# First expert found from the first half's counts, its splits dealt out anew between three engines, and group numbers computed earlier

## The chip, the core and the metric

The kernel runs on one core of one Trainium2 chip. The metric is the device time of the whole program in microseconds (us), lower is better. The engines are TensorE (PE: matmuls; PEld: its weight loads), VectorE (DVE), ScalarE (ACT), GpSimd (POOL) and SyncE (SP, which here only issues transfers).
## What is computed

Three stages in a row on 3072 tokens of 384 channels: a recurrent attention, a mixture of experts with soft slots (8 experts, 4 slots each), and a routed mixture of experts. The change lies in the last one:

```python
def _moe2_ref(x, w_skip, w_gate, w1, w2):
    do_compute = x @ w_skip > 0
    out = x.copy()
    xc = x[do_compute]
    logits = xc @ w_gate
    e_idx = np.argmax(logits, axis=1)
    probs = softmax(logits)                     # over the 8 experts
    gate_w = probs[np.arange(len(xc)), e_idx]
    y = np.zeros_like(xc)
    for e in range(8):
        mask = e_idx == e
        if not mask.any(): continue
        y[mask] = gate_w[mask, None] * (np.maximum(xc[mask] @ w1[e], 0) @ w2[e])
    out[do_compute] = xc + y
```

Tokens of one expert are not gathered. The 24 tiles of 128 tokens (TILES) make 6 groups of 4 tiles (GT = 4, GROUPS = 6), and an expert is computed for each whole group in which any token chose it; the gate of the others is zero. With the inputs used here one expert is found, in all 6 groups.

## The kernel before

The program is written out engine by engine, with semaphores between them. The attention and the soft experts end at about 165 us. What follows is called the hand-over here, and after it the loop over the groups.

**Routing.** TensorE forms the routing logits of the 24 tiles, 12 to a half (RT = 12). VectorE turns each half into a one-hot mask `routed` (the loop at L862 to L873, eight small instructions a half). `count(h)` (L1493 to L1496) is a matmul that sums a half's mask to counts per tile and expert. VectorE then works through a chain of small linked instructions (L881 to L902) on both halves' counts: which experts occur (`exp_any`), the first of them (`first_expert`, semaphore `first_known`), the last (`past_expert`, semaphore `flags`), and for each group and expert the number of the next group with work (`next_group`) and whether there is one (`left_flag`, semaphore `left_ready`).

**First outputs.** `first_output(u)` (L1473) computes the soft mixture's output of tile u into one of four PSUM banks, u % 4. A take, `take_x2(u)` (L876 on VectorE, L1095 on ScalarE), copies it to `x2`; tile u + 4 waits for the take of tile u. Tiles 15, 17, 20 and 22 are VectorE's, the other 20 ScalarE's. In between, `keep_warm` issues matmuls whose result nobody uses. When all are taken, SyncE stores all 4608 KB of `x2` (L555).

**The first expert's head.** `slot_hidden(q)` forms a quarter of g = w1 applied to the soft outputs (4 quarters), which ScalarE copies rounded (`high_of_g`) and VectorE completes with the rest (`low_of_g`). Quarter 0 of w1 and of w2 is loaded ahead for all experts (`w1q`, `w2q`); the other three (`w1e`, `w2e`) are loaded by SyncE when `first_known` is set (L543, L545). Each quarter of w2 is split likewise into `w2_hi` (ScalarE, L1093) and `w2_lo` (VectorE, L913).

**The group loop.** For f from 0 to 7, `hidden(f)` (L1541, one matmul) gives a block of 512 tokens, ScalarE's `high_of_h(f)` (L1108) and VectorE's `low_of_h(f)` (L917) split it into `h_hi` and `h_lo`, and `second(f)` (L1530 to L1532, 12 matmuls) multiplies it with w2. `hidden(f + 2)` is issued right behind `second(f)`. At the group's end VectorE adds gate times y to `x2` (L965, four instructions) and SyncE stores four tiles (L562). Each engine runs the loop `routed_work` (L387) on registers of its own. `go_on` (L407) loads two numbers, `left_flag` (L383) and `next_group` (L380), for the next group. `loop_registers` (L412) loads the first values before the loop, and needs `flags` and `left_ready`. VectorE runs `go_on` at the start of a group:

```python
            def group(e, g, ng, ne):
                go_on(dve, g_at, more, e, g)
                for f in range(3, FT):
                    low_of_h(f, ng)
```

The steps f = 0, 1 and 2 of a group are issued ahead of it, on every engine.

Of the kernel before, what the change touches and what calls it, by code (L numbers as in the profile page):

```python
# [21 lines left out]
def build(nc, rT, kT, r_nat, k_nat, v_nat, w_col, u_row, phi, w1a, w2a, w_skip, w_gate, w1b, w2b, out):  # L22
# [18 lines left out]
    GT = 4  # L41
# [11 lines left out]
    U_COUNT, U_FIRST, U_HIDDEN, U_QUARTER, U_EXP = 10, 16, 20, 22, 10  # L53
    RL_REP, KEEP = 12, 8
    U_EARLY, RL_EARLY, RL_EVERY = 5, 10, 3
    RT = TILES // 2
    assert C == P and B == GE == REP == P // SLOTS and HALVES == 2
# [130 lines left out]
    exp_sum = sb("exp_sum", [1, E])  # L188
    exp_rank = sb("exp_rank", [1, E])
    first_rank = sb("first_rank", [1, 1])  # L190
    upto = sb("upto", [1, GROUPS])
# [49 lines left out]
    with ExitStack() as ctx:  # L241
        def sem(name):
# [42 lines left out]
        rl_done, left_ready, first_known = sem("rl_done"), sem("left_ready"), sem("first_known")  # L285
        w1e_in, w2e_in = [sem(f"w1e_in{n}") for n in range(2)], [sem(f"w2e_in{n}") for n in range(2)]
        gate_sum, gate_ready, exp_flagged = sem("gate_sum"), sem("gate_ready"), sem("exp_flagged")
        w1q_in, w2q_in, exp_known, upto_set = (
            sem("w1q_in"), sem("w2q_in"), sem("exp_known"), sem("upto_set"))
# [4 lines left out]
        stored, finished = sem("stored"), sem("finished")  # L294
# [9 lines left out]
        def by_scalar(u):  # L304

            return u not in (15, 17, 20, 22)
# [78 lines left out]
        def routed_work(eng, expert, group, first, past, g_at, more):  # L385

            ne, ng = eng.alloc_register("experts_done"), eng.alloc_register("groups_done")  # L387
            here, following = eng.alloc_register("group_here"), eng.alloc_register("following_expert")
            eng.reg_mov(ne, 1)
            eng.reg_mov(ng, 0)  # L390
            with eng.Fori(first, past) as e:
                with eng.Fori(0, GROUPS):
                    with eng.If(eng.snap(more) > 0):
                        eng.reg_mov(here, g_at)
                        group(e, eng.snap(here, min_val=0, max_val=GROUPS - 1), eng.snap(ng), eng.snap(ne))
                        eng.reg_add(ng, ng, 1)
                eng.wait_ge(exp_flagged, 1)
                with when_any(eng, exp_flag[0:1, bass.ds(e + 1, 1)]):
                    eng.reg_mov(following, e + 1)
                    e_next = eng.snap(following, min_val=0, max_val=E - 1)  # L400
# [11 lines left out]
        def loop_registers(eng, e_first, ahead=lambda: None):  # L412

            eng.wait_ge(flags, 1)
            past = load_past_expert(eng)
            ahead()
            eng.wait_ge(left_ready, 1)
            g_at, more = eng.alloc_register("group_at"), eng.alloc_register("more_groups")
# [1210 lines left out]
```

## Time and profile before

| | before |
|---|---|
| time, median of 3 runs | 303.61 us (303.21 to 307.46) |
| the profiled execution, device time | 303.3 us |
| its span in the profile | 301.5 us |
| PE busy | 290.6 us, 96% |
| DVE busy | 182.5 us, 61% |
| ACT busy | 85.8 us, 28% |
| POOL busy | 63.9 us, 21% |
| granted TensorE clock, mean over the span | 0.998 |

A line of the timeline reads: start in us, duration, engine, line of the kernel, operation, output<-inputs, shape, xcount of instructions merged into the line, and in brackets the idle time of the engine just before with what ended it. "issue" is time in which the engine waited for nothing that the profile shows. In lines of groups, three numbers with strokes are the minimum, median and maximum duration in ns. Matmul records overlap: in a dense stream a new 128x384 matmul starts every 0.17 us, though each record is 0.33 us long.

### The profile page before, as it was taken

How to read it: one execution, taken by the hardware profiler on the slowest of the kernel's cores; microseconds unless marked ns; L12 is line 12 of the kernel's file. 1: busy time of each engine (PE TensorE's matmuls, PEld its weight loads, DVE VectorE, ACT ScalarE, POOL GpSimd, SP SyncE). 2: the span in 40 equal slices, each digit the busy share in tenths (PEclk: the TensorE clock that was granted, in tenths of full speed). 3: DMA queues.
4: the chain of work that ended last, by engine and by line, in shares of the span. 5: the costliest groups of instructions: out<-in, count | busy, mean ns of one | idle time of the engine just before them, and what ended most of it. 6: DMA issues, size and time to landing. Idle time of an engine off the chain costs nothing.

```text
span 301.5 us, 8498 instructions
## 1 busy us (share of the span) xinstructions
PE 290.6 (96%) x3074; PEld 241.3 (80%) x3075; DVE 182.5 (61%) x422; ACT 85.8 (28%) x181; POOL 63.9 (21%) x103
## 2 busy tenths in 40 slices
PE   7998999999999999999899999999999999999994
PEld 7977788787878887643446878899999999999994
DVE  4699979888798897447532786243262432534323
ACT  1122223132322223513221775231322313223120
POOL 1497545555546320200000010000000000000000
PEclk9999999999999999999999999999999999999999
DMA  6999898888869969999999569902020020200202
GB/s 172 273 252 284 261 280 233 255 251 258 232 207 297 269 202 400 400 430 421 426 354 364 182 228 380 335 3 104 0 104 0 0 104 0 104 0 0 104 0 104
DMA packets 31311, 62.37 MB, mean 207 GB/s; under 512 B 4912, under 2 KB 22960, under 8 KB 30256
## 3 DMA queue, kind: packets, MB, share of 16 engines
q1 hardware_dynamic: 27824, 56.70, 56.5%
q10 hardware_dynamic: 3456, 5.25, 6.3%
q8 instruction: 21, 0.34, 0.5%
q14 instruction: 10, 0.08, 0.1%
HBM read 52.49 MB, written 9.44 MB: 205 GB/s over the span
## 4 chain that ended last, share of the span: by engine, by line
PE 82%; DVE 5%; DMA 5%; SPq 3%; issue 2%; DVEq 1%; ACT 1%; ACTq 0%
PE ps L1530 11%; PE ps L1531 10%; PE ps L1532 10%; PE ps L1257 8%; PE ps L1199 7%; PE ps L1280 4%; PE ps L1219 4%; PE ps L1408 4%; PE ps L1427 4%; PE ps L1541 3%; PE ps L1288 3%; DMA w2e<-w2b 3%; PE ps L1269 3%; PE ps L1233 2%; DMA raw<-rT 2%
## 5 line engine op out<-in xcount | busy, mean ns | idle before, releaser
L917 DVE SCALAR_TENSOR_TENSOR h_lo<-ps,h_hi 128x512 fp32r<-128x512 f32 x48 | 32.7, 690 | 65.7 <-ACT h_hi L1108 63.1
L1530 PE MATMUL ps<-w_hi,h_hi 128*128 128x384 f32 x192 | 65.3, 340 | 1.4 <-DVE h_lo L917 0.6
L1531 PE MATMUL ps<-w_lo,h_hi 128*128 128x384 f32 x192 | 64.5, 336 | 0.0
L1532 PE MATMUL ps<-w_hi,h_lo 128*128 128x384 f32 x192 | 64.3, 335 | 0.0
L1108 ACT ACTIVATE h_hi<-ps 128x512 fp32r<-128x512 f32 x48 | 28.2, 599 | 81.0 <-PE ps L1541 75.0
L608 POOL TENSOR_TENSOR kt<-raw,dec_k 128x512 f32<-128x512 f32 x23 | 36.3, 1580 | 38.7 <-PE ps L1199 25.2
L1530 PEld LDWEIGHTS ps<-w_hi,h_hi 128*128 128x128 f32 x192 | 36.0, 188 | 5.4 <-issue 3.4
L1531 PEld LDWEIGHTS ps<-w_lo,h_hi 128*128 128x128 f32 x192 | 36.0, 188 | 1.2
L1532 PEld LDWEIGHTS ps<-w_hi,h_lo 128*128 128x128 f32 x192 | 36.0, 188 | 0.0
L738 DVE TENSOR_TENSOR at<-ps,mask 128x1024 f32<-128x1024 f32 x24 | 29.2, 1218 | 1.2 <-PE ps L1199 1.2
L992 ACT ACTIVATE xt<-ps 128x384 f32<-128x384 f32 x24 | 11.7, 491 | 61.3 <-PE ps L1288 43.3
L1199 PE MATMUL ps<-rt,kt 48*128 48x128 f32 x384 | 27.9, 285 | 0.5 <-POOL kt L608 0.5
L1199 PEld LDWEIGHTS ps<-rt,kt 48*128 48x128 f32 x384 | 23.3, 187 | 4.6 <-issue 3.6
L1257 PE MATMUL ps<-at,vn 128*64 128x128 f32 x384 | 26.6, 279 | 0.0
L1257 PEld LDWEIGHTS ps<-at,vn 128*64 128x64 f32 x384 | 20.7, 136 | 4.9 <-issue 4.5
L600 POOL TENSOR_TENSOR ks<-kn,dec_n 128x384 f32<-128x384 f32 x20 | 22.0, 1100 | 12.0 <-PE ps L1269 10.9
L719 DVE TENSOR_TENSOR rt<-raw,dec_r 128x512 f32<-128x512 f32 x24 | 17.9, 745 | 2.3 <-DMA raw<-rT 2.1
L985 ACT ACTIVATE yt<-ps 128x512 f32<-128x512 f32 x24 | 14.3, 598 | 15.9 <-PE ps L1257 15.9
L741 DVE TENSOR_TENSOR rk<-raw 128x512 f32<-128x512 f32 x24 | 17.9, 744 | 0.3 <-PE ps L1233 0.3
L1541 PE MATMUL ps<-c,g 128*128 x48 | 17.3, 398 | 0.3 <-DVE g L907 0.3
L710 DVE TENSOR_TENSOR x<-x,ps 128x192 f32<-128x192 f32 x24 | 8.5, 354 | 12.6 <-PE ps L1280 12.4
L1280 PE MATMUL ps<-ident,yt 128*128 128x128 f32 x96 | 15.7, 286 | 0.0
(188 smaller groups left out, 376.3 us busy)
## 6 DMA issues: line engine op xcount, KB each, us to landing
w_first<-w1a SPq DMA_DIRECT2D x8, 768.0 KB, 7.4
w_first<-w2a SPq DMA_DIRECT2D x8, 768.0 KB, 7.1
a_slot<-w1a SPq DMA_DIRECT2D x4, 1536.0 KB, 15.0
x_slot<-w2a SPq DMA_DIRECT2D x3, 1536.0 KB, 13.8
out<-x SPq DMA_DIRECT2D x1, 4608.0 KB, 14.8
out<-x SPq DMA_DIRECT2D x24, 192.0 KB, 1.9
kn<-k_nat SPq DMA_DIRECT2D x20, 192.0 KB, 5.5
vn<-v_nat SPq DMA_DIRECT2D x20, 192.0 KB, 6.1
```

Of the source, the lines that this page charges most:

```text
L600: pool.tensor_tensor(ks[b % 2][:, :, 0:D], x_heads(kn[b][:]), dec_n[:, :, 0:D], ALU.mult).then_inc(ks_ready, 1)
L608: pool.tensor_tensor(kt[b % 2][:], k_raw[b], dec_k[:], ALU.mult).then_inc(kt_ready, 1)
L738: dve.tensor_tensor(at[i][:], scores.rearrange("p (h c) -> p h c", c=C), bcast(mask[:], 1, H), ALU.mult).then_inc(at_ready, 1)
L917: dve.scalar_tensor_tensor(out=h_lo[f % HB][:], in0=bank[4 + f % HB], scalar=0.0, in1=h_hi[f % HB][:].bitcast(F32), op0=ALU.max, op1=ALU.s ...
L1108: act.activation(h_hi[f % HB][:], bank[4 + f % HB], ACT.Relu).then_inc(hhi_ready, 1)
L1199: last = pe.matmul(scores[:, (h * PAIRS + q) * C:(h * PAIRS + q + 1) * C], kt[i][rows, q, :], rt[i][rows, q, :], start=True, stop=True, sk ...
L1257: last = pe.matmul(y_of(q, h), vn[b][:, v0:v0 + HALF], at[i][:, h * PAIRS + q, :], start=(q < 2 and not with_state), stop=True, skip_group ...
L1280: last = pe.transpose(bank[to][:, q * P:(q + 1) * P], yt[b % 2][:, q % 2, q // 2, :], ident[:])
L1530: pe.matmul(bank[t][:, 0:DM], hh, w2_hi[:, f, :], start=(f == 0), stop=False)
L1531: pe.matmul(bank[t][:, 0:DM], hh, w2_lo[:, f, :], start=False, stop=False)
L1532: last = pe.matmul(bank[t][:, 0:DM], hl, w2_hi[:, f, :], start=False, stop=(f == FT - 1))
L1541: pe.matmul(bank[4 + f % HB], g4[:, f * P:(f + 1) * P], c4[:, bass.ds(start, GN)], start=True, stop=True).then_inc(l1_done, 1)
```

## The change

- **First expert from half the counts.** VectorE's chain behind `count(0)` finds the first expert of the first half (`first_known`) and then the first group in which it occurs (`first_group`, semaphore `group_known`). Only then does it route the second half. `count(1)` moves behind `slot_hidden(0)` on TensorE.
- **The tables** of group numbers move: VectorE copies the second half's counts out of PSUM (`counts_ready`), GpSimd works on them, VectorE makes the six reductions `nxt` behind its last take, GpSimd makes the flags and `next_group` (`left_ready` 1 and 2), and `past_expert` is made between two splits. `loop_registers` needs `group_known` alone; the last expert (`all_known`) is read later, on TensorE between `slot_hidden(2)` and `slot_hidden(3)`, on the other engines ahead of the loop.
- **Splits and outputs.** `w2_hi` of quarter 0 is made by GpSimd (`first_split`), not by ScalarE. ScalarE's exponential of the routing moves behind the split of quarter 1. VectorE's tiles become 13, 17, 20 and 22. Tiles 10 to 15 are computed behind `count(1)`, 16 to 20 behind `start_group`, 21 to 23 behind `slot_hidden(1)`. `keep_warm(3, 7)` becomes `keep_warm(1, 7)`.
- **Group loop.** VectorE does `low_of_h(3)` and `low_of_h(4)` ahead of `go_on`, and behind it writes down the wait values, row numbers and gate positions of the group in registers, ahead of `low_of_h(5)`. SyncE writes down its tile numbers ahead of `go_on`.
- The loop over experts runs from 0 with an inner loop for the current expert; with one expert it still runs once.

```diff
+            pool.wait_ge(first_known, 1)
+            e_first = load_first_expert(pool)
+            pool.wait_ge(w2q_in, 16 * FQ)
+            pool.tensor_copy(w2_hi[:, 0:FQ], w2_rows(e_first, 0)).then_inc(first_split, 1)
...
+            route(0)
+            dve.wait_ge(count_done, 1)
+            dve.wait_ge(upto_set, 1)
+            front = slice(0, HG)
+            link(dve.tensor_reduce(pair_any[:, front], bank[5][0:1, 0:RT * E].rearrange("p (g t e) -> p g e t", g=HG, t=GT), AX, ALU.max))
+            link(dve.scalar_tensor_tensor(out=pair_any[:, front], in0=pair_any[:, front], scalar=0.5, in1=bcast(upto[:, front], 2, E),
+                                          op0=ALU.is_gt, op1=ALU.mult))
+            link(dve.tensor_reduce(near[:], pair_any[:, front].rearrange("p g e -> p e g"), AX, ALU.max))
+            link(dve.scalar_tensor_tensor(out=exp_rank[:], in0=near[:], scalar=0.5, in1=rank[:], op0=ALU.is_gt, op1=ALU.mult))
+            link(dve.tensor_reduce(first_rank[:], exp_rank[:], AX, ALU.min))
+            dve.tensor_scalar(first_expert[:], first_rank[:], -1.0, float(E), ALU.min, ALU.add).then_inc(first_known, 1)
...                                     # seven more small instructions: opened, closed, first_group
+            route(1)
...
+            e_first = load_first_expert(dve)
+            dve.wait_ge(count_done, 2)
+            dve.tensor_copy(counts[:].rearrange("p g t e -> p (g t e)"), bank[5][0:1, RT * E:2 * RT * E]).then_inc(counts_ready, 1)
+            low_of_g(0)
             take_x2(by_vector[0])
-            low_of_g(0)
-            take_x2(by_vector[1])
-            e_first = load_first_expert(dve)
+            dve.wait_ge(first_split, 1)
             low_of_w2(0, e_first)
             low_of_h(0, 0)
...
+            g_at, more = loop_registers(dve)
+            rest_of_expert(e_first, 0, 0, last_expert)
             dve.wait_ge(gate_sum, 4)
             dve.reciprocal(rs1[:], rs1[:]).then_inc(gate_sum, 1)
-            past, g_at, more = loop_registers(dve, e_first)
-            rest_of_expert(e_first, 0, 0)
+            past = all_known(dve)
...
             def group(e, g, ng, ne):
+                low_of_h(3, ng)
+                low_of_h(4, ng)
                 go_on(dve, g_at, more, e, g)
-                for f in range(3, FT):
+                stored_then = dve.snap(ng * (16 * GT) + 16)
+                whole = [dve.snap(ng * GT + (t + 1 + GT)) for t in range(GT)]
+                row_at = [dve.snap((g * GT + t) * DM, min_val=0, max_val=(TILES - 1) * DM) for t in range(GT)]
+                gate_at = [dve.snap((g * GT + t) * E + e, min_val=0, max_val=TILES * E - 1) for t in range(GT)]
+                for f in range(5, FT):
                     low_of_h(f, ng)
...                                     # ScalarE
+            take_outputs(0, U_COUNT)
             act.wait_ge(first_known, 1)
             e_first = load_first_expert(act)
+            act.sem_inc(w2hi_ready, 1)
             high_of_g(0)
+            take_outputs(U_COUNT, U_HIDDEN)
             high_of_h(0, 0)
+            take_outputs(U_HIDDEN, U_HIDDEN + 1)
             high_of_h(1, 0)
+            take_outputs(U_HIDDEN + 1, TILES)
+            g_at, more = loop_registers(act)
...                                     # TensorE
-            keep_warm(3, 7)
+            keep_warm(1, 7)
...
             slot_hidden(0, e_first)
-            past, g_at, more = loop_registers(pe, e_first, outputs_ahead)
+            g_at, more = loop_registers(pe)
             start = start_of(g_at)
-            first_output(U_HIDDEN - 1)
+            count(1)
+            for u in range(U_COUNT, U_HIDDEN):
+                first_output(u)
             pe.wait_ge(g4_ready, 1)
+            pe.wait_ge(counts_ready, 1)
             start_group(start, 0)
```

## Rows read from the trace of the kernel before

**Rows 1.** Busy time by stretch, all engines: hand-over, and one whole group
```profile
core 0: us, PE busy (x) PEld busy (x) DVE busy (x) ACT busy (x) POOL busy (x), PEclk, DMA share, GB/s
...
169.20:185.90 16.70, 15.49 (x80) 12.39 (x79) 12.19 (x41) 12.22 (x28) 1.90 (x6) 1.00 0.65 226
...
205.93:224.85 18.92, 18.84 (x104) 18.02 (x105) 7.54 (x12) 4.68 (x8) 0.00 (x0) 1.00 0.12 43
```

**Rows 2.** Chain in order of time, 172 to 191 us: start, us, what
```profile
172.00 0.36 DVE exp_sum L883
...
173.07 0.15 DVE first_expert L888
...
174.21 0.40 SPq L543
...
175.91 8.42 DMA w2e<-w2b
...
187.77 1.00 DVEq L383
...
189.20 1.02 DVEq L380
```

**Rows 3.** Timeline of TensorE in the hand-over and the first group
```profile
169.19 0.33 PE L1495 MATMUL ps<-routed,ones_col 128*1 128x96 f32 x2
...
171.64 0.33 PE L1495 MATMUL ps<-routed,ones_col 128*1 128x96 f32 x2
...
174.84 1.56 PE L1508 MATMUL ps<-w1q,so_t 128*128 x6 [0.17 <-issue]
...
177.48 0.73 PE L1541 MATMUL ps<-c,g 128*128 x2 [0.28 <-DVE g L907]
...
180.26 0.41 PE L1530 MATMUL ps<-w_hi,h_hi 128*128 128x384 f32 x1
...
185.90 0.43 PE L1530 MATMUL ps<-w_hi,h_hi 128*128 128x384 f32 x1 [0.47 <-issue]
...
190.41 0.40 PE L1541 MATMUL ps<-c,g 128*128 x1
191.40 0.44 PE L1530 MATMUL ps<-w_hi,h_hi 128*128 128x384 f32 x1 [0.60 <-DVE h_lo L917]
```

**Rows 4.** Timeline of VectorE: first and last instruction of the second half's routing
```profile
169.30 0.26 DVE L866 TENSOR_REDUCE rc<-ps 128x12 f32<-128x96 f32 x1 [0.18 <-PE ps L1483]
...
170.92 0.26 DVE L873 TENSOR_TENSOR routed<-rb,rc 128x96 f32<-128x96 f32 x1
```

**Rows 5.** Timeline of ScalarE in the hand-over: four takes, and the first w2 split
```profile
173.02 1.62 ACT L1097 ACTIVATE x<-ps 128x384 f32<-128x384 f32 x4
...
177.08 0.85 ACT L1093 ACTIVATE w_hi<-w2q 128x768 fp32r x1
```

**Rows 6.** A VectorE line by its instructions, then GpSimd and VectorE timelines
```profile
L741 DVE TENSOR_TENSOR rk<-raw x24: 673/682/1592, 11.6 to 119.3; 128x512 f32<-128x512 f32 x24
...
23.22 1.28 POOL L608 TENSOR_TENSOR kt<-raw,dec_k 128x512 f32<-128x512 f32 x1
...
23.45 1.59 DVE L741 TENSOR_TENSOR rk<-raw 128x512 f32<-128x512 f32 x1
```

**Rows 7.** Sequencer instructions by line, over all six groups
```profile
L383 DVEq TENSOR_LOAD <-left_flag x6: 302/304/1004, 187.8 to 283.2; - x6
...
L965 DVEq FUSED_REGOPS  x48: 46/112/198, 202.1 to 297.9; - x48
...
L561 SPq ALU_OP  x18: 37/37/55, 203.8 to 299.0; - x18
```

**Rows 8.** Timelines of VectorE and TensorE in the second group
```profile
211.57 0.69 DVE L917 SCALAR_TENSOR_TENSOR h_lo<-ps,h_hi 128x512 fp32r<-128x512 f32 x1 [1.63 <-ACT h_hi L1108]
...
213.89 0.69 DVE L917 SCALAR_TENSOR_TENSOR h_lo<-ps,h_hi 128x512 fp32r<-128x512 f32 x1 [1.63 <-ACT h_hi L1108]
...
215.30 0.34 PE L1530 MATMUL ps<-w_hi,h_hi 128*128 128x384 f32 x1
```

More of the change, by code:

```diff
@@ L187, in build @@
     exp_any = sb("exp_any", [1, E])
-    exp_sum = sb("exp_sum", [1, E])
+    near = sb("near", [1, E])
     exp_rank = sb("exp_rank", [1, E])
     first_rank = sb("first_rank", [1, 1])
+    opened, closed = sb("opened", [1, E]), sb("closed", [1, E])
+    last_near = sb("last_near", [1, 1])
+    first_group = sb("first_group", [1, 1], I32)
+    counts = sb("counts", [1, HG, GT, E])
     upto = sb("upto", [1, GROUPS])
@@ L304, in by_scalar @@
         def by_scalar(u):
-            return u not in (15, 17, 20, 22)
+            return u not in (13, 17, 20, 22)
         n_scalar = sum(by_scalar(u) for u in range(TILES))
@@ L383, in load_left, with routed_work @@
             return eng.value_load(left_flag[0:1, bass.ds(g * E + e, 1)], min_val=0, max_val=1)
-        def routed_work(eng, expert, group, first, past, g_at, more):
+        def routed_work(eng, expert, group, e_first, past, g_at, more):
             ne, ng = eng.alloc_register("experts_done"), eng.alloc_register("groups_done")
-            here, following = eng.alloc_register("group_here"), eng.alloc_register("following_expert")
+            here, current = eng.alloc_register("group_here"), eng.alloc_register("current_expert")
             eng.reg_mov(ne, 1)
             eng.reg_mov(ng, 0)
-            with eng.Fori(first, past) as e:
+            eng.reg_mov(current, e_first)
+            eng.wait_ge(left_ready, 2)
+            with eng.Fori(0, past + 1) as e:
                 with eng.Fori(0, GROUPS):
@@ L558, in group @@
                 waits = [fixed(GT * ng + GT + t + 1) for t in range(GT)]
+                tiles = [sp.snap(g * GT + t, min_val=0, max_val=TILES - 1) for t in range(GT)]
                 go_on(sp, g_at, more, e, g)
@@ L568, in _ @@
             store_rows()
-            past, g_at, more = loop_registers(sp, e_first)
+            g_at, more = loop_registers(sp)
+            past = all_known(sp)
             ng = routed_work(sp, expert, group, e_first, past, g_at, more)
@@ L859, in _, with route @@
             low_of_c(5)
-            for h in range(2):
+            def route(h):
                 tiles = slice(h * RT, (h + 1) * RT)
@@ L1113, in rest_of_expert @@
                 high_of_w2(1, e)
+                between()
                 high_of_g(2, ne)
@@ L1500, in _ @@
                 first_output(u)
-            count(1)
-            for u in range(U_COUNT, U_FIRST):
-                first_output(u)
             def slot_hidden(q, e):
@@ L1545, in start_group, with rest_of_expert @@
                 hidden(1, start, ng)
-            def rest_of_expert(e, ne, ng, start, free=None):
+            def rest_of_expert(e, ne, ng, start, free=None, ahead=lambda: None):
                 second(0, ng, ne, free)
@@ L1550, in rest_of_expert @@
                 slot_hidden(2, e)
+                known = ahead()
                 pe.wait_ge(g4_ready, ne * GQ + 2)
@@ L1554, in rest_of_expert @@
                 hidden(2, start, ng)
+                return known
             pe.sem_inc(l2_done, AHEAD)
```

150 lines of the change are left out of this document (78 added, 72 removed).

## Prediction

> **What bounds the kernel now.** I read the stretches first. In a whole group of the loop TensorE is busy 18.84 of 18.92 us, while VectorE is busy 7.54 and ScalarE 4.68 [rows 1]. The loop is TensorE's, and nothing here shortens its work. In the hand-over (169.2 to 185.9) it is busy 15.49 of 16.70 us, with VectorE and ScalarE at 12.2 each, so all three are close together there [rows 1]. The clock column says 1.00, the upper level (2.4 GHz), in both. Next I read the chain in order of time, to see what the hand-over waits for. It goes from the counts (172.00) to `first_expert` (done at 173.22), SyncE's loads, the landing of the last part of w2 at 184.33, and then two register loads of 1.0 us each on VectorE's sequencer (L383, L380) [rows 2]. The timeline of TensorE gives the price of those: `second(3)` starts at 191.40 after an idle 0.60, and `second(1)` at 185.90 after 0.47 [rows 3]. So what can be won lies in the 22 us from 169 to 191, and is some 2.5 us at most; what can be lost lies in the loop, where each delay comes up to six times.
>
> **First expert.** Before, VectorE starts the chain 0.36 us behind the start of `count(1)` (171.64 to 172.00) and has `first_expert` 1.22 us later, after five instructions [rows 2, 3]. After, `count(0)` starts at 169.19 as before; six instructions, the first on half the columns, take about 1.3 us, so the expert is known at 169.19 + 0.36 + 1.3 = 170.85, 2.35 us earlier. SyncE's loads, issued from 174.21, go out from 171.9, and the last lands near 182.0.
>
> **The second half pays for it.** Seven more small instructions for the first group (about 1.1 us at the same pitch) stand ahead of the second half's routing. It began at 169.30 and took 1.88 us to the end of L873 [rows 4]; now it runs from 171.9 to 173.8. GpSimd meanwhile copies 768 columns to `w2_hi`. The trace shows no such copy. Its product of 512 columns takes 1.28 us, so a copy of one input lies between ScalarE's 0.85 and 1.9, and I take 1.2 [rows 5, 6]. VectorE's L741, 0.68 us at the median, took 1.59 where it started 0.23 us into GpSimd's L608, ending 0.54 behind it: it stood still for what was left of GpSimd's instruction [rows 6]. The third routing instruction also reads two operands from SBUF, so I add 0.6 (0 to 1.3), and the mask is ready at 174.4. (The Trainium skill, "SBUF — State Buffer", "Who interferes with whom", says that one of the two blocks fully until the other is done; by that the 0.6 stands, and without it the hand-over would be 0.6 us shorter. By that rule, the trace agrees.) TensorE has finished `slot_hidden(0)` (1.2 us, now from about 172.1) by then and idles 1.1 us ahead of `count(1)`. That wait is new.
>
> **From there to `second(0)`.** Outputs 10 to 15 go through four banks and wait for takes, of which ScalarE makes one in 0.40 us (four in 1.62) [rows 5], so `start_group` begins at about 176.0, not 177.48 [rows 3]: 1.5 us won. ScalarE then sets the pace. From its first take at about 174.95 it makes nine takes to tile 21, 3.6 us, and two `h_hi` of 0.55: 179.65, with tile 23 behind it. `second(0)` can start at 180.0, not 180.26. Moving 0.85 us of split and the exponential off ScalarE is what makes this possible; most of the 2.35 us is lost in the banks. Two dropped `keep_warm` lie under waits and are worth nothing by themselves.
>
> **To `second(1)`.** It was 5.64 us from `second(0)` to `second(1)` [rows 3]. Of that, the 0.47 were TensorE's sequencer setting up the loop. After, the set-up stays, and a load of the last expert comes ahead of `slot_hidden(3)`, gated by GpSimd's tables and VectorE's two small instructions at about 182.2. It costs 0.3 to 1.0 us plus 0.2, mostly beside `slot_hidden(2)`. I take 5.4 us, so `second(1)` at 185.4: **−0.5** (−1.3 to +0.5).
>
> **VectorE's start of the loop.** The two loads leave their place in front of `low_of_h(3)`; one load of the last expert takes it and just fits. Without it `second(3)` would have started as soon as `hidden(4)` was through, at 190.41 plus 0.23 (512 columns where 384 take 0.17): 191.40 − 190.64 = **−0.76** [rows 3]. But the same two loads now stand between `low_of_h(4)` and `low_of_h(5)`. Their price in the first group was 1.00 + 1.02 of loading, 0.43 of register work between them, as much behind and 0.2 ahead, 3.08 us in all, while SyncE's 4608 KB store was moving [rows 2]; the median load is 0.302, so in later groups it is 0.6 + 1.06 = 1.66 [rows 7]. Room: `low_of_h(4)` starts at 211.57 and `second(5)` at 215.30, 3.73 us, less 0.69 for the instruction and 0.2 for the release and TensorE's restart, 2.84 [rows 8]. Behind `go_on` come the new register values, x. Bounds for x: nothing, if they are worked out only where used, as SyncE's wait values are, which are written down ahead of `go_on` and yet show as ALU_OP at the wait (L561); and 13 values at a mean 0.12 each, 1.6 us, going by the 0.112 of L965's [rows 7]. I take 0.6, in between. First group: 3.08 + 0.1 + 0.6 − 2.84 = **+0.94** (0 if the loads are short, to 1.9). Queued behind are `low_of_h(5)` to `(7)`, and TensorE waits for them. Later groups: 1.66 + 0.1 + 0.6 = 2.36, under 2.84: **0** (up to 0.52 each at x = 1.6, 2.6 in five groups).
>
> **The end and the rest.** With row numbers ready, the last group's first addition starts up to 0.2 us sooner (L965's register work is 0.198 at most [rows 7]); I take **−0.1** (−0.3 to 0). In the other groups this work lies beside the additions. GpSimd's tables (about 13 instructions of 0.35) run beside TensorE, and if they were late, the load of the last expert would be: that is in the range of `second(1)`.
>
> **Sum:** −0.5 − 0.76 + 0.94 + 0 − 0.1 = −0.42. The profiled execution took 303.3 us (span 301.5, and 1.8 around it), 0.3 below the median of the runs. 303.3 − 0.4 = **302.9 us**.
>
> **Rivals.** (a) *The head's gain arrives whole.* `second(1)` at 184.6, no stall at `low_of_h(5)` since the store is done or x is nothing: −1.3 − 0.76 + 0 − 0.3 = −2.4, 300.9. For it: the loads of w2 land 2.3 us earlier and the store starts earlier. Against: the store runs 14 us and the loads at 190 fall in it again. (b) *The register work of the loop becomes the bound, slower.* Place: between `low_of_h(4)` and `(5)` in every group. It decides from 1.66 + 0.1 + x > 2.84, x > 1.08. At x = 1.6: +0.52 × 5, and in the first group +1.94: −0.5 − 0.76 + 1.94 + 2.6 − 0.1 = +3.2, 306.5. For it: L965's register work for one row and gate takes two instructions of 0.05 to 0.2 [rows 7], and four such pairs are asked for; against: they are short and packed several to an instruction, and SyncE's are not executed ahead at all. (c) *The earlier expert brings nothing.* Banks, the port and the new wait at `count(1)` eat it, `second(1)` stays at 185.9, and the loads only change place: 0 − 0.76 + 0.94 = +0.2, 303.5. For it: ScalarE and VectorE are busy 12.2 of 16.7 us each there. (d) *The clock falls.* TensorE idles about 1.1 us ahead of `count(1)` and has less warming; in the trace it idles 0.60 at most and stays at the upper level. If the granted clock went to 0.5 for 4 us of matmuls it would cost 4 us, 306.9. [...]
>
> **How the numbers follow.** My forecast, 301.9 to 303.9 with the middle at 302.9: 0.45. (a) 0.18, (b) 0.12, (c) 0.2, which ends inside the same 303.9, (d) 0.03, something unseen 0.02. The range must leave out no more than 2 in 10: from (a)'s 300.9 to 306.0, a little short of (b)'s 306.5; below and above that lie half of (a), of (b) and (d), not quite 2 in 10. Two per cent of 303.3 is 6.1 us, about what a measurement of this kernel can tell from no change; no case reaches 297.2, and (b) and (d) together with a late `second(1)` barely reach 309.4. Within 2%: 0.96; faster 0.02; slower 0.02.
>
> **What would show it.** Right: `first_expert` near 170.9; VectorE's routing of the second half stretched beside GpSimd's copy; `count(1)` near 174.4 with TensorE idle before it; `second(1)` near 185.4; no wait at `second(3)`, a wait of about 1 us at `second(5)` of the first group and none at `second(5)` of the others. Wrong: a wait at `second(5)` in each group (b); no wait at the first (a); TensorE's granted clock under 0.9 in the hand-over (d).

## The result, and the profile after

The median is 302.97 us after the change (301.29 to 305.70, 22 runs) and 304.50 us before, run beside it (303.16 to 310.54, 22 runs). The ratio is 0.9961, 95% interval 0.9943 to 0.9980: a gain of 0.4%, or 1.2 us (the two medians lie 1.5 apart). Some executions fall in a slower state of the chip, and the ratios are taken without them. The change's profiled execution took 301.67 us (span 299.7 us, granted clock 1.000), against 303.3 us and 301.5 us before: 1.8 us of span. The forecast was 302.9 us. The number was hit, but its working wasn't: both large terms were too cautious, and what made up for it was a starting point 1.2 us too low.

The stages of the profiled executions say most here. I count them from the start of TensorE's first routing matmul, since what lies ahead of it is the same code and yet moves that start from 164.7 to 169.5 us over the executions of this study. The table holds starts on TensorE in us: the number in `second(f)` is the loop step f of the first group, "next" is `second(1)` of the second group, "last" the last matmul, and "end" the start of the last recorded instruction, 0.05 us ahead of the end of the span.

| | counted from (us) | `count(1)` | `slot_hidden(0)` | `start_group` | `second(0)` | `second(1)` | `second(3)` | `second(5)` | next | last | end |
|---|---|---|---|---|---|---|---|---|---|---|---|
| before | 165.49 | 6.15 | 9.34 | 11.99 | 14.77 | 20.41 | 25.91 | 30.65 | 40.44 | 131.84 | 135.96 |
| after | 165.35 | 8.54 | 7.08 | 9.83 | 13.55 | 19.18 | 23.91 | 28.67 | 38.69 | 130.15 | 134.27 |

So `second(0)` and `second(1)` come 1.22 sooner, `second(1)` to `second(3)` takes 4.73 and not 5.50 (0.77 gained), `second(3)` to "next" takes 14.78 and not 14.53 (0.25 lost), the rest 0.06 more, and the last matmul to the end 4.12 in both. That is 1.69 in all; the other 0.14 of the span is where the first routing matmul starts, which is noise.

After, busy time by stretch: hand-over, first group, second group (the same columns as [rows 1]):
```profile
core 0: us, PE busy (x) PEld busy (x) DVE busy (x) ACT busy (x) POOL busy (x), PEclk, DMA share, GB/s
169.05:184.54 15.49, 14.99 (x81) 12.21 (x79) 11.83 (x42) 10.87 (x27) 6.28 (x16) 1.00 0.74 247
184.54:204.05 19.51, 19.31 (x105) 17.91 (x105) 9.29 (x16) 5.46 (x11) 0.78 (x2) 1.00 0.56 200
204.05:222.97 18.92, 18.89 (x104) 18.09 (x104) 7.54 (x12) 4.60 (x8) 0.00 (x0) 1.00 0.11 41
```
The whole group is as long as in [rows 1], 18.92 us. The hand-over is 15.49 long instead of 16.70, and TensorE is idle for 0.50 of it, not 1.21.

After, timeline of VectorE and of GpSimd around the early expert, and of VectorE in the first group (answers to [rows 4]):
```profile
170.47 0.14 DVE L924 TENSOR_SCALAR first_expert<-first_rank 1x1 int32<-1x1 f32 x1
...
171.59 0.23 DVE L905 TENSOR_REDUCE rc<-ps 128x12 f32<-128x96 f32 x1
...
172.98 0.17 DVE L911 TENSOR_TENSOR rc<-rc,rd 128x12 f32<-128x12 f32 x1
173.18 0.26 DVE L912 TENSOR_TENSOR routed<-rb,rc 128x96 f32<-128x96 f32 x1
...
182.97 0.48 DVE L943 SCALAR_TENSOR_TENSOR g<-g_hi,lam,ps 128x256 fp32r<-128x256 f32 x1 [0.77 <-ACT g_hi L1148]
...
190.18 0.69 DVE L953 SCALAR_TENSOR_TENSOR h_lo<-ps,h_hi 128x512 fp32r<-128x512 f32 x1 [1.33 <-ACT h_hi L1166]
193.28 0.69 DVE L953 SCALAR_TENSOR_TENSOR h_lo<-ps,h_hi 128x512 fp32r<-128x512 f32 x1 [2.41 <-ACT h_hi L1166]
```
```profile
171.59 0.82 POOL L664 CAST w_hi<-w2q 128x768 fp32r x1 [8.55 <-DVE first_expert L924]
```
The expert is known at 170.61. The routing of the second half takes 1.85 us (171.59 to 173.44), the 1.88 of [rows 4]: GpSimd's copy beside it (171.59 to 172.41) cost it nothing. The `g` of 182.97 and the two `low_of_h` at the bottom, `(4)` and `(5)`, matter below.

After, timeline of TensorE (answers to [rows 3]):
```profile
171.99 0.61 PE L1235 MATMUL ps<-ident 128*128 128x128 f32 x4
172.43 1.53 PE L1566 MATMUL ps<-w1q,so_t 128*128 x6
173.89 0.33 PE L1556 MATMUL ps<-routed,ones_col 128*1 128x96 f32 x2
174.15 0.97 PE L1537 MATMUL ps<-so,c 128*128 128x384 f32 x4
175.18 0.72 PE L1599 MATMUL ps<-c,g 128*128 x2
...
176.81 0.45 PE L1537 MATMUL ps<-so,c 128*128 128x384 f32 x1 [0.20 <-ACT x L1155]
177.09 1.46 PE L1566 MATMUL ps<-w1e,so_t 128*128 128x256 f32 x6
178.20 0.87 PE L1537 MATMUL ps<-so,c 128*128 128x384 f32 x3
178.91 0.34 PE L1588 MATMUL ps<-w_hi,h_hi 128*128 128x384 f32 x1
...
181.06 3.12 PE L1566 MATMUL ps<-w1e,so_t 128*128 128x256 f32 x12
183.83 0.58 PE L1599 MATMUL ps<-c,g 128*128 x1
184.54 0.43 PE L1588 MATMUL ps<-w_hi,h_hi 128*128 128x384 f32 x1
...
194.03 0.44 PE L1588 MATMUL ps<-w_hi,h_hi 128*128 128x384 f32 x1
```
From 171.99 to `second(0)` at 178.91 one wait is shown, 0.20 us: the output of tile 20 (176.81) waits until ScalarE has taken tile 16 out of the same bank. Nothing stands idle ahead of `count(1)` (173.89). Behind `count(1)` (L1556) come four outputs, not six.

After, timeline of ScalarE, and then sequencer instructions by line over all groups (answers to [rows 5] and [rows 7]; L389 loads `left_flag`, L386 `next_group`, L383 the last expert):
```profile
174.63 1.25 ACT L1155 ACTIVATE x<-ps 128x384 f32<-128x384 f32 x3 [0.24 <-PE ps L1537]
...
176.24 0.52 ACT L1155 ACTIVATE x<-ps 128x384 f32<-128x384 f32 x1
...
178.76 0.87 ACT L1155 ACTIVATE x<-ps 128x384 f32<-128x384 f32 x2 [0.75 <-PE ps L1537]
```
```profile
L389 DVEq TENSOR_LOAD <-left_flag x6: 301/306/1026, 190.4 to 285.7; - x6
...
L386 DVEq TENSOR_LOAD <-next_group x6: 302/303/1010, 191.9 to 286.4; - x6
...
L383 PEldq TENSOR_LOAD <-past_expert x1: 898/898/898, 181.4 to 181.4; - x1
...
L1023 DVEq FUSED_REGOPS  x48: 46/112/198, 200.1 to 296.1; - x48
```
The line at 176.24 is the take of tile 16, over at 176.76, and no wait of ScalarE is shown between 174.63 and it: up to the output of tile 20 ScalarE still sets the pace. At 178.76 it waits 0.75 for TensorE, so from there it no longer does. The loads on VectorE are as slow in the first group as in [rows 2], 1.026 and 1.010 us, and 0.30 in the others. The last line is the surprise: L1023 is the addition at the group's end, and its register instructions are the 48 of [rows 7], same minimum, median and maximum. The numbers written down ahead in registers are still worked out where they are used.

One part of the change's description has to be put right. Tiles 10 and 11 are computed ahead of `slot_hidden(0)`, and behind `count(1)` come only 12 to 15.

### The profile page after: what moved, and what is told of

Read it like the earlier page. It is cut to its first block, busy times and chain, and to the rows that moved or that the text cites. A ratio compares the mean times of both kernels' runs of the same rounds, so it can differ in the third digit from the quotient of the medians.

```text
span 299.7 us, 8518 instructions
## 1 busy us (share of the span) xinstructions
PE 290.1 (97%) x3074; PEld 241.5 (81%) x3075; DVE 181.2 (60%) x424; ACT 84.6 (28%) x180; POOL 69.9 (23%) x114
## 4 chain that ended last, share of the span: by engine, by line
PE 89%; SPq 2%; DVE 2%; DMA 2%; issue 2%; ACT 1%; DVEq 0%; ACTq 0%
PE ps L1588 12%; PE ps L1589 11%; PE ps L1590 11%; PE ps L1318 8%; PE ps L1260 8%; PE ps L1341 4%; PE ps L1280 4%; PE ps L1469 4%; PE ps L1599 4%; PE ps L1349 4%; PE ps L1488 4%; PE ps L1330 3%; PE ps L1294 3%; DMA raw<-rT 2%; PE ps L1566 2%
## 5 line engine op out<-in xcount | busy, mean ns | idle before, releaser
L612 POOL TENSOR_TENSOR ks<-kn,dec_n 128x384 f32<-128x384 f32 x20 | 22.6, 1131 | 10.5 <-PE ps L1330 10.0
L758 DVE TENSOR_TENSOR rt<-raw,dec_r 128x512 f32<-128x512 f32 x24 | 16.8, 701 | 2.5 <-DMA raw<-rT 2.3
L1235 PE MATMUL ps<-ident 128*128 128x128 f32 x84 | 14.3, 324 | 1.8 <-POOL mask L594 1.8
```

Of the source, the lines that this page charges most:

```text
L612: pool.tensor_tensor(ks[b % 2][:, :, 0:D], x_heads(kn[b][:]), dec_n[:, :, 0:D], ALU.mult).then_inc(ks_ready, 1)
```

## The experiments

Of each run the median and its ratio to the kernel before are given, and then the stages of its profiled execution, counted as above. Times in brackets with a plus sign are against the changed kernel. The stages repeat far better than the times do. A second execution of the changed kernel (e9) agreed with the first within 0.04 us in every stage up to the end, and in all six other executions whose code is the same up to there (e2, e3, e4, e9, e10, e12) `second(0)` comes at 13.55 or 13.56. The medians scatter by more than most effects below: of e5, e6, e7 and e8, which were measured side by side, e7 ends latest by its stages and has the lowest median. So what each edit costs is read from the stages of one execution each, and the timed runs rarely confirm it.

### The order of VectorE's loads

**Loads behind `low_of_h(4)`, nothing else changed (on the kernel before).**
```diff
-                go_on(dve, g_at, more, e, g)
-                for f in range(3, FT):
+                low_of_h(3, ng)
+                low_of_h(4, ng)
+                go_on(dve, g_at, more, e, g)
+                for f in range(5, FT):
                     low_of_h(f, ng)
```

> The kernel before with one edit: VectorE does low_of_h(3) and low_of_h(4) of a group ahead of its two register loads (go_on). Theory (the loads of the first group are what second(3) waited 0.6 us for; behind low_of_h(4) they have room for all but 0.2 us): second(3) follows hidden(4) without a wait, second(5) of the first group waits about 0.1 to 0.3 us, no wait in the other groups, the span is 0.6 us shorter than before's, the time 0.998 of it. Rival (the loop's order is worth nothing by itself, since another wait takes its place): second(5) waits as long as second(3) did, 0.6 us or more, and the span is unchanged.

Median 303.93 us, ratio 0.9976 (0.9946 to 1.0007), span 301.7. `second(1)` to `second(3)` fell from 5.50 to 4.74, about as in the changed kernel. The end came only 0.13 sooner, because `second(1)` was 0.34 late in this execution and because `second(3)` to "next" took 0.25 longer, again as in the changed kernel. This timeline of its VectorE shows why `second(1)` was late:
```profile
184.20 0.96 DVE L913 TENSOR_TENSOR w_lo<-w2e,w_hi 128x768 fp32r<-128x768 f32 x1 [1.34 <-ACT w_hi L1095]
185.07 0.47 DVE L907 SCALAR_TENSOR_TENSOR g<-g_hi,lam,ps 128x256 fp32r<-128x256 f32 x1
```
The split of `g` waited for a w2 split that ran until 185.16. That one waited for ScalarE's part, which had waited 0.98 us for w2's transfer (0.41 in the kernel before, not at all in the changed kernel, which starts that transfer 2.6 us sooner). In the kernel before, counted alike, the same `g` started 0.34 sooner. So the reorder is worth 0.76 at `second(3)` and costs 0.25 behind it, 0.5 net; the timed runs can't tell even that from nothing.

**Loads first again (on the changed kernel).**
```diff
-                low_of_h(3, ng)
-                low_of_h(4, ng)
                 go_on(dve, g_at, more, e, g)
...
-                for f in range(5, FT):
+                for f in range(3, FT):
                     low_of_h(f, ng)
```

> The changed kernel with one edit undone: the two register loads stand in front of low_of_h(3) again. Theory (in the changed kernel the load of the last expert already fills the time ahead of low_of_h(3), so the two slow loads come on top): low_of_h(3) starts near 191.2 us instead of 188.2, second(3) waits about 2.7 us, the span is 2.3 to 2.6 us longer than the changed kernel's, 302.1 against 299.7, and the change is then slower than before. Rival (the two edits add up independently): only the 0.8 us that the wait at second(3) cost before comes back, 300.3.

Median 306.30 us, ratio 1.0047 (1.0014 to 1.0079): slower than the kernel before. Its TensorE and VectorE:
```profile
191.92 0.44 PE L1586 MATMUL ps<-w_hi,h_hi 128*128 128x384 f32 x1 [2.43 <-DVE h_lo L953]
```
```profile
191.18 1.29 DVE L953 SCALAR_TENSOR_TENSOR h_lo<-ps,h_hi 128x512 fp32r<-128x512 f32 x2 [4.07 <-ACT h_hi L1164]
```
`second(3)` is 2.58 us later than in the changed kernel and the end 2.54. Three slow loads (the last expert and the two of `go_on`) now stand in one row ahead of `low_of_h(3)`. The expectation (2.3 to 2.6 us, slower than before) held. So the two halves of the change aren't additive: the new head without the new order of the loop loses all that it gained and more.

### Numbers written down ahead

```diff
-                stored_then = dve.snap(ng * (16 * GT) + 16)
-                whole = [dve.snap(ng * GT + (t + 1 + GT)) for t in range(GT)]
-                row_at = ...
-                gate_at = ...
...
-                dve.wait_ge(stored, stored_then)
+                dve.wait_ge(stored, ng * (16 * GT) + 16)
```
(and the old form of the wait, the row and the gate in the loop over t)

> The changed kernel with the group numbers of VectorE written as before, at their waits. Theory (the trace after shows the register work of the additions at the waits all the same, 0.198 and 0.046 us, so nothing is computed ahead): the same instructions on VectorE's sequencer, the same span within the noise of an execution, 299.7, ratio to the changed kernel 1.000. Rival (they are computed ahead and take room between low_of_h(4) and low_of_h(5)): the wait at second(5) of the first group shrinks, and the last additions start later.

Median 302.13 us, ratio 0.9909 (0.9868 to 0.9950). All stages are within 0.06 of the changed kernel's, the end 134.26 against 134.27, and this is its register work:
```profile
L1019 DVEq FUSED_REGOPS  x48: 46/112/198, 200.2 to 296.3; - x48
```
It is the row of the changed kernel, and of the kernel before. This part of the change is nothing at all: the instructions are the same in number, place and time.

### What makes a register load slow

```diff
-            sp.dma_start(outv, x2[:]).then_inc(stored, 16)
+            sp.dma_start(outv[:, 0:1], x2[:, 0:1]).then_inc(stored, 16)
```
This leaves out the early store of 23 of the 24 tiles.

> The changed kernel whose first store writes one tile of 192 KB instead of all 24 (4608 KB); it leaves out the store of the other 23 tiles there, which the group loop stores again. Theory (register loads take 1.0 us because the store is moving): VectorE's two loads of the first group take about 0.30 us each, low_of_h(5) is on time, second(5) of the first group does not wait, and TensorE's load of the last expert drops from 0.9 to 0.3 us: second(1) up to 0.3 us sooner, span 0.2 to 0.6 us shorter. Rival (the first loads of a loop are slow whatever the transfers do): the loads stay at 1.0 us and the span is unchanged.

Median 302.17 us, ratio 0.9914 (0.9878 to 0.9951). VectorE's loads over its six groups, TensorE's load of the last expert, and VectorE's `low_of_h(5)`:
```profile
L386 DVEq TENSOR_LOAD <-next_group x6: 303/303/308, 192.3 to 287.3; - x6
...
L389 DVEq TENSOR_LOAD <-left_flag x6: 301/303/321, 191.5 to 286.5; - x6
...
L383 PEldq TENSOR_LOAD <-past_expert x1: 307/307/307, 182.5 to 182.5; - x1
```
```profile
193.60 0.69 DVE L953 SCALAR_TENSOR_TENSOR h_lo<-ps,h_hi 128x512 fp32r<-128x512 f32 x1 [1.63 <-ACT h_hi L1166]
```
The longest of twelve loads is 0.321 us where it was 1.026, and the wait of `low_of_h(5)` is the 1.63 of any other group. `second(3)` to "next" is 14.53 again, so the whole price of the loads' new place is 0.25 us, and the moving store is what makes them slow. One part of the expectation missed: TensorE's load took 0.307 instead of 0.898, and yet `second(1)` came at 19.16, only 0.02 sooner. That load is not on the path (more under "What sets `second(1)`").

### The head: warming, GpSimd's copy, ScalarE, the early expert

**`keep_warm` as before.**
```diff
-            keep_warm(1, 7)
+            keep_warm(3, 7)
```

> The changed kernel with keep_warm(3, 7) ahead of slot_hidden(0) instead of keep_warm(1, 7). The prediction held the two dropped ones to be worth nothing, since they lie under waits. In the trace after, slot_hidden(0) starts at 172.43 us, close behind the last warming matmul, while the expert's number was loaded earlier. Theory (they are on the path there): slot_hidden(0) starts 0.3 to 0.45 us later, count(1), start_group and second(1) too, span up to 0.4 us longer. Rival (the wait for the routing of the second half ahead of count(1) swallows it): count(1) and all behind it at the same time, span unchanged.

Median 303.45 us, ratio 1.0003 (0.9963 to 1.0043). `slot_hidden(0)` came at 7.51 (+0.43), `count(1)` 0.37 later, `start_group` 0.22, `second(0)` at 13.92 (+0.37), the end 0.42 later. The four matmuls of warming cost their full time in the end. At `start_group` a part is hidden, and it is back at the output of tile 20, whose wait for ScalarE is 0.35 instead of 0.20.

**GpSimd's copy made twice.**
```diff
+            pool.tensor_copy(w2_hi[:, 0:FQ], w2_rows(e_first, 0)).then_inc(table, 1)
+            steps[0] += 1
+            pool.wait_ge(table, steps[0])
             pool.tensor_copy(w2_hi[:, 0:FQ], w2_rows(e_first, 0)).then_inc(first_split, 1)
```

> The changed kernel in which GpSimd makes the copy of w2's first quarter twice, one behind the other, so that it is at work until about 173.4 us, across VectorE's routing of the second half (which has instructions with two operands from SBUF from 172.3 us on). Theory (such an instruction stands still while GpSimd's runs, as L741 did before): one routing instruction takes up to 1.1 us more, count(1) comes up to 1 us later and TensorE idles for it; span 0.5 to 1 us longer. Rival (a copy of one input does not hold VectorE up): the routing takes its 1.6 us as in the trace after, span unchanged. The result is the same.

Median 303.33 us, ratio 0.9985 (0.9951 to 1.0018). GpSimd, then VectorE:
```profile
172.32 0.82 POOL L664 CAST w_hi<-w2q 128x768 fp32r x1 [8.56 <-DVE first_expert L927]
173.21 0.82 POOL L667 CAST w_hi<-w2q 128x768 fp32r x1
```
```profile
173.05 0.25 DVE L911 TENSOR_TENSOR rb<-rb,prio 128x96 f32<-128x96 f32 x1
...
173.70 0.36 DVE L914 TENSOR_TENSOR rc<-rc,rd 128x12 f32<-128x12 f32 x1
```
L914, with both inputs in SBUF (the on-chip memory that the engines share), takes 0.17 where GpSimd is idle (L911 in the rows of the changed kernel) and 0.36 here, ending at 174.06, 0.03 behind the copy. The instruction L911 here, which also has two inputs from SBUF, began 0.09 us ahead of the first copy's end and took its usual 0.25. So the hold-up exists; it was 0.19 us here and none in the changed kernel. (The Trainium skill, "SBUF — State Buffer", "Who interferes with whom": an exclusive lock on the shared ports. L914 agrees with it; L911 shows nothing of it, and no run here has a hold-up that costs more than the 0.19.)

`count(1)` stayed at 8.53, since it waits for `slot_hidden(0)` ahead of it and not for the mask. But the end came 0.17 later. The way there is VectorE: its load of the expert's number (0.55 us) stands behind the routing, and behind that the copy of the counts and the split of `g`, for which TensorE waits at `start_group` (10.00, +0.17). The theory expected 0.5 to 1 us, by way of `count(1)`, and is wrong in both.

**The first split back on ScalarE.**
```diff
-            pool.tensor_copy(w2_hi[:, 0:FQ], w2_rows(e_first, 0)).then_inc(first_split, 1)
...                                     # ScalarE, behind the takes up to tile 15
+            act.wait_ge(w2q_in, 16 * FQ)
+            high_of_w2(0, e_first)
```

> The changed kernel with the first quarter's w2_hi made by ScalarE behind its takes of tiles 10 to 15, as it was made there before, and not by GpSimd. Theory (ScalarE sets the pace between start_group and second(0)): its 0.85 us shift high_of_h(0) and the takes behind it, second(0) starts 0.6 to 0.9 us later, and most of that reaches the end. Rival (TensorE's own work hides it): second(0) within 0.2 us of the changed kernel's.

Median 302.59 us, ratio 0.9955 (0.9919 to 0.9990), span 301.0. Its ScalarE and TensorE:
```profile
175.90 0.86 ACT L1148 ACTIVATE w_hi<-w2q 128x768 fp32r x1
```
```profile
177.68 0.44 PE L1535 MATMUL ps<-so,c 128*128 128x384 f32 x1 [0.92 <-ACT x L1152]
```
`second(0)` came at 14.65 (+1.10), more than the 0.6 to 0.9 expected, and the end 1.15 later in the profile. Of this 0.72 is TensorE's wait for a bank, 0.92 instead of 0.20. The rest is ahead of `second(0)`:
```profile
180.15 0.41 PE L1586 MATMUL ps<-w_hi,h_hi 128*128 128x384 f32 x1 [0.21 <-DVE x L935]
```
TensorE waits there for VectorE's take of tile 20. VectorE was late because its own part of this split waited 1.25 us for ScalarE's. The timed runs show none of this: the ratio, 0.9955, is no worse than the 0.9961 of the changed kernel's 22 runs, and its interval overlaps that of e9 (0.9919).

**The first expert only behind both halves' routing.**
```diff
             route(0)
+            route(1)
...
-            route(1)
```

> The changed kernel with VectorE's routing of the second half ahead of the chain that finds the first expert (both halves routed first; the expert still from the first half's counts alone). Theory (the early expert is what lets slot_hidden(0) start early, and everything behind follows): first_expert about 1.7 us later, slot_hidden(0) too by 0.8 to 1.3 us, as it then waits, count(1) not later, second(1) 0.5 to 1.0 us later. Rival (banks and takes set the pace anyway, the early expert brings nothing): second(1) within 0.2 us.

Median 303.00 us, ratio 0.9991 (0.9959 to 1.0023). Its TensorE:
```profile
172.70 1.56 PE L1566 MATMUL ps<-w1q,so_t 128*128 x6 [0.80 <-issue]
```
`slot_hidden(0)` came at 8.03 (+0.95) with an idle 0.80 ahead of it, which the profile puts down to "issue": the sequencer waits there to read the expert's number. `count(1)`, expected not later, came 0.98 later, as it stands behind `slot_hidden(0)`. `second(0)` moved by 1.00 and the end by 0.93. So the place of the expert ahead of the second half's routing is worth 0.9 us by this trace. The transfers of the expert's weights, issued 1.5 us later, added nothing: no split waits for them here either.

The expert was known 1.52 later, yet TensorE's load of its number started only 0.98 later (7.08, and 6.09 in the changed kernel). The difference is slack. In the changed kernel that load starts 0.83 us behind the known expert, at 171.44, because TensorE's sequencer comes to it from the output of tile 11, and by the order of the program that output waits for ScalarE's take of tile 7, over at 171.08. The expert is thus known earlier than TensorE can use it.

### What sets `second(1)`

The twelve `slot_hidden` matmuls took 2.75 us before and 3.12 after, with the load of the last expert between them. Here TensorE doesn't read it; its register gets the constant 0, the value it has with these inputs.
```diff
-            past = rest_of_expert(e_first, 0, 0, start, of_tile[TILES - GT:], lambda: all_known(pe))
+            rest_of_expert(e_first, 0, 0, start, of_tile[TILES - GT:])
+            last = pe.alloc_register("last_expert")
+            pe.reg_mov(last, 0)
+            past = pe.snap(last, min_val=0, max_val=E - 1)
```

> The changed kernel, but TensorE doesn't read the number of the last expert ahead of slot_hidden(3): its register gets the constant 0 (the value that it has here), so what is left out is the reading on this one engine. Stages count from the first routing matmul; the changed kernel has second(0) at 13.55, second(1) at 19.17, so 5.62 between them, and its trace shows the load taking 0.898 on TensorE's sequencer, with slot_hidden(3) starting 0.1 to 0.3 us behind it. Theory: that load stands on the path of the head, since TensorE's queue holds only some 0.8 us of matmuls ahead of it, and it is worth the 0.37 by which the twelve slot matmuls are longer than before (3.12 against 2.75): second(1) at 18.8, and the end 0.3 to 0.4 us sooner, if VectorE and ScalarE keep up (slot 3's split of g must be ready 0.3 sooner; it is waited for at hidden(2)). Rival: the queue covers the load and it was the splits (hidden(2) waits for g3, ready at 184.6) that set second(1): second(1) stays at 19.1 to 19.2 and the end moves by less than 0.1. A second rival: the loop's set-up, now 0.34 us sooner than before, needs the wait of the load to be that early, and comes back onto the path without it: second(1) at 19.1 again, with an idle 0.3 ahead of it.

Median 303.11 us, ratio 0.9940 (0.9899 to 0.9981). TensorE, VectorE, and the new register instruction and the first of the loop's set-up:
```profile
185.23 2.75 PE L1566 MATMUL ps<-w1e,so_t 128*128 128x256 f32 x12
187.68 0.54 PE L1599 MATMUL ps<-c,g 128*128 x1
188.99 0.43 PE L1588 MATMUL ps<-w_hi,h_hi 128*128 128x384 f32 x1 [0.77 <-issue]
```
```profile
187.14 0.48 DVE L943 SCALAR_TENSOR_TENSOR g<-g_hi,lam,ps 128x256 fp32r<-128x256 f32 x1 [0.77 <-ACT g_hi L1148]
```
```profile
L1636 PEldq MOVE  x1: 35/35/35, 187.7 to 187.7; - x1
...
L395 PEldq MOVE  x1: 35/35/35, 188.0 to 188.0; - x1
```
The matmuls are back at 2.75, and `second(1)` comes 0.29 later, at 19.47, and the end 0.21 later. The theory (18.8) falls. Neither rival has the number; the first has the cause. The `g` for which `hidden(2)` waits is done at 18.10, as in the changed kernel, load or no load, and the 0.29 come from the edit itself. `hidden(2)` waits for the split of `g`; behind that wait, and not ahead of it, come the register instructions that set up the loop (L395 to L402, about 1.0 us). Here the `g` is done at 187.62, the first move follows at 187.67, and `second(1)` at 188.99, 1.36 behind `g`; 0.28 of that are the two moves that this kernel adds. In the changed kernel `g` is done at 183.45, the set-up starts at 183.5, and `second(1)` follows 1.08 behind `g`; in the kernel before, `g` ends at 184.84, L389 starts at 184.9 and `second(1)` at 185.90, 1.06 behind. In e1, e6, e7 and e8 it is 1.06, 1.17, 1.17 and 1.08. So `slot_hidden(3)` has slack here, and the 0.37 us by which the twelve matmuls are longer cost nothing. This run alone doesn't prove it, with its two added moves; e4 does it without them, where the load was 0.59 us shorter and `second(1)` came 0.02 sooner.

### Two versions meant to beat both

**The changed kernel a second time, beside these two**

> The changed kernel itself, once more, on the chip on which the next two run, as their yardstick. The stages of the hand-over, counted from the first routing matmul, come out within 0.1 us of the trace after; what differs between executions lies ahead of it.

Median 302.49 us, ratio 0.9919 (0.9891 to 0.9948), end at 134.23. The 22 runs of the result gave 0.9961, so ratios of the same kernel differ by 0.4% from one measurement to the next.

**VectorE's two loads parted by `low_of_h(5)`; then also without `keep_warm(1, 7)`.**
```diff
-                go_on(dve, g_at, more, e, g)
+                dve.reg_mov(more, load_left(dve, g + 1, e))
...
-                for f in range(5, FT):
+                low_of_h(5, ng)
+                dve.reg_mov(g_at, load_group(dve, g + 1, e))
+                for f in range(6, FT):
                     low_of_h(f, ng)
```

> The changed kernel with the two register loads of VectorE's group loop parted: left_flag behind low_of_h(4), next_group behind low_of_h(5), each with one step to hide under. Theory: neither load delays a low_of_h even at 1.0 us, the 0.22 us at second(5) of the first group go, everything else is unchanged: 0.2 us shorter from the first routing matmul to the end. Rival (what is late at second(5) comes back at second(6) or at the group's turn): no change.

> The same with no keep_warm at all ahead of slot_hidden(0). Theory (it lies on the path, like the two that the change dropped, until the expert's number or the second half's mask is later): slot_hidden(0) and count(1) 0.2 to 0.4 us sooner, 0.4 to 0.6 us less than the changed kernel in all. Rival (the mask of the second half, ready near 173.45 us, is then what TensorE waits for, or the clock falls): less than 0.1 us won beside the parted loads, or the granted clock under 0.99.

Medians 301.88 us, ratio 0.9894 (0.9863 to 0.9925), and 301.83 us, ratio 0.9903 (0.9873 to 0.9934). In the first, VectorE's `low_of_h(5)`:
```profile
195.88 0.69 DVE L953 SCALAR_TENSOR_TENSOR h_lo<-ps,h_hi 128x512 fp32r<-128x512 f32 x1 [1.63 <-ACT h_hi L1168]
```
The wait is 1.63, as in any other group. `second(5)` came at 28.53 and "next" at 38.45, the end at 134.05: 0.18 sooner than in e9, against the 0.22 hoped for. Without the warming the end was at 133.97, another 0.08, and not the 0.2 or more expected: `slot_hidden(0)` came at 7.04, only 0.04 sooner, since TensorE's load of the expert's number starts no sooner (6.08, and 6.09 in the changed kernel) and TensorE then waits for it. The rival's bound, less than 0.1, held. The stages and both medians (0.6 us under e9's) point the same way, but the intervals of the ratios overlap e9's: against the kernel before both are faster, against the changed kernel the timed runs don't prove it.

## Why the prediction was right, and where it wasn't

The sum was −0.42 us and the stages give −1.69. The direction was right, and two of the mechanisms (the early expert, the wait at `second(3)`) carried the gain, but the sizes were too timid. That 302.9 lies so close to the 302.97 measured is mostly luck. The forecast started from a profiled execution of 303.3 us, and the median of 22 runs before is 304.50, 1.2 higher; the gain of 0.4 was too small by 1.1 (1.5 between the medians). The two errors cancel. The profiled execution after, at 301.67, is 1.2 below the forecast. By stages, rival (a) was the nearer one: the head's gain nearly whole, and the stall at `second(5)` small.

**Head, −0.5 predicted, −1.22 measured.** Three steps failed. "Nine takes to tile 21" was a misreading of the diff: with `U_COUNT` at 12, tiles 10 and 11 are computed ahead of `slot_hidden(0)`, and 12 to 15 behind `count(1)`. ScalarE has seven takes to tile 21, and two takes of 0.4 us are 0.8 of the 1.1 by which `second(0)` came sooner than 180.0. The other 0.3 is ScalarE's first take, at 174.63 and not 174.95, since the wait at `count(1)` didn't come. "ScalarE then sets the pace" holds up to the output of tile 20 (its wait of 0.20, and e7, where more work on ScalarE made it 0.92); from there TensorE's own work sets it. And "worth nothing" for the dropped warming was wrong: four warming matmuls are worth 0.42 (e5). That the 0.85 us of split had to leave ScalarE is confirmed (e7), and the early expert is worth 0.93 (e8). These gains can't be added: together they exceed the 1.22.

**The mask and `count(1)`.** Predicted: mask ready at 174.4, TensorE idle 1.1 ahead of it. Measured: 173.44 and none. The chain was 0.24 sooner (170.61 for 170.85; 0.14 of it is the earlier first routing matmul), the routing began 0.31 sooner, and the term of 0.6 for the port was zero. The copy took 0.82, not 1.2, so it was over at 172.41, and the first routing instruction with two inputs from SBUF (the fourth, not the third) started 0.08 ahead of that. The mechanism is real (e6), its size in this place was wrong.

**`second(0)` to `second(1)`, 5.4 predicted, 5.63 measured (5.64 before).** The 5.4 follows from no sum of rows, and the step that weighed the load's cost, "mostly beside `slot_hidden(2)`", asked the wrong question. The stretch is the chain `second(0)`, `slot_hidden(2)`, ScalarE's `g_hi`, VectorE's `g`, the set-up of the loop, and the change makes none of these shorter; e4 and e12 show that the load is off it.

**`second(3)`, −0.76 predicted, −0.77 measured**, and −0.76 in e1. This is the part that was read right from [rows 3]: an idle that the trace named, less what remains when its releaser is gone.

**`second(5)` of the first group, +0.94 predicted, +0.25 measured.** The stretch of 3.08 us was right: it is 3.10 from the start of `low_of_h(4)` to that of `(5)`. The 0.7 added to it (0.6 for x, the new numbers in registers, and 0.1) was nothing, x being zero by e3, and release and restart were 0.06 and not 0.2. 3.10 + 0.69 + 0.06 = 3.85 against a room of 3.73 is 0.12, the delay that `second(5)` shows; another 0.13 follows up to the next group. The bound "nothing, as with SyncE's wait values" was the right one; SyncE's row stood in the profile as evidence of the same construct, and I took a middle value against it. Rival (b) fell with it.

**Later groups 0 predicted, 0.06 in all measured. The end −0.1 predicted, 0 measured**: the addition's register work wasn't moved. Rival (c) fell by the 1.22, and rival (d) by the clock, 1.00 in the three stretches shown.

## What to carry over

Read from the profile where a value is computed, not from where the source writes it down: an expression kept in a name may cost nothing and gain nothing. When a head gets faster, ask which slow loads and waits then meet in the next stretch; here the faster head and the reordered loop were worth 1.7 us together, and the faster head alone made the kernel slower. When the total of a forecast comes true, compare its terms too, and its starting point. And look for waits ahead of a sequencer's bookkeeping: the set-up of a loop that stands behind a wait for data is on the path whole, while the matmuls beside it may have slack.

## What the runs showed of the hardware

- In the changed kernel a load of a register (TENSOR_LOAD) took 0.30 us on VectorE's sequencer in the later groups, 0.56 for the first expert's number at 173.5 us, ahead of the store, and 1.01 to 1.09 while the 4608 KB store moved. On TensorE's it took 0.30, 0.49 and 0.90. With the store cut to one tile all twelve of VectorE's loop loads took 0.30 to 0.32, and TensorE's load of the last expert 0.31 (e4).
- GpSimd's copy of 128x768 to fp32r takes 0.82 us, just below ScalarE's 0.85 for the same split [rows 5]. A two-input instruction of VectorE that met it stood still until 0.03 us behind its end (0.36 instead of 0.17); one that started 0.09 us before its end was not held (e6), nor one that started 0.08 before it (the changed kernel).
- TensorE stopped for 0.80 us ahead of `slot_hidden(0)` for a register value without the profile naming a releaser (e8); "issue" can be a sequencer that waits.
- Register work that stands behind a wait in the program starts only when the wait is over: TensorE's set-up of the loop began 0.05 us behind the awaited `g`, in the changed kernel and in e12, and `second(1)` followed the `g` by 1.06 to 1.17 us in six kernels without added moves.
